# Second MLP: turns, fractions, sines and products over 1024 columns at once instead of twice 512

## The edit

Each of the four element-wise operations of a step is issued once over both blocks of the pair, [128, 2, 512], instead of once per block, and the counts of the semaphores between them follow. The product still raises its semaphore by 2 per pair, in one go at its end. `behind_first`, which had stood between the two fractions, now stands ahead of the one.

```diff
             def turns_of(j, r):
                 act.wait_ge(h_up, j + 1)
-                for h in range(2):
-                    nc.scalar.activation(turns[:, h, :], banks_of(r)[:, h, :], ACT.Copy,
-                                         bias=QUARTER).then_inc(turns_done, 1)
+                nc.scalar.activation(turns, banks_of(r), ACT.Copy, bias=QUARTER).then_inc(turns_done, 1)
...
             def cos_of(j, r):
-                for h in range(2):
-                    act.wait_ge(frac_done, j * 2 + (h + 1))
-                    frac = fracs[:, r % 2, h, :]
-                    nc.scalar.activation(frac, frac, ACT.Sin, scale=TWO_PI_BELOW).then_inc(cos_done, 1)
+                act.wait_ge(frac_done, j + 1)
+                frac = fracs[:, r % 2, :, :]
+                nc.scalar.activation(frac, frac, ACT.Sin, scale=TWO_PI_BELOW).then_inc(cos_done, 1)
...
-            def frac_of(j, r, h):
-                dve.wait_ge(turns_done, j * 2 + (h + 1))
-                nc.vector.scalar_tensor_tensor(fracs[:, r % 2, h, :], banks_of(r)[:, h, :], QUARTER, turns[:, h, :],
+            def frac_of(j, r):
+                dve.wait_ge(turns_done, j + 1)
+                nc.vector.scalar_tensor_tensor(fracs[:, r % 2, :, :], banks_of(r), QUARTER, turns,
                                                op0=ALU.add, op1=ALU.subtract).then_inc(frac_done, 1)
-            def prod_of(j, r, h):
-                if h == 0 and not (isinstance(j, int) and j < 2):
+            def prod_of(j, r):
+                if not (isinstance(j, int) and j < 2):
                     dve.wait_ge(lo2, j * 2 - 2)
-                dve.wait_ge(cos_done, j * 2 + (h + 1))
-                nc.vector.tensor_tensor(two(hid, r)[:, h, :], fracs[:, r % 2, h, :], banks_of(r)[:, h, :],
-                                        ALU.mult).then_inc(prod2_done, 1)
+                dve.wait_ge(cos_done, j + 1)
+                nc.vector.tensor_tensor(two(hid, r), fracs[:, r % 2, :, :], banks_of(r),
+                                        ALU.mult).then_inc(prod2_done, 2)
             def step2(t, r, behind_first=None, ahead_of_prod=None, at_end=None):
                 j = t * TWOS + r
-                frac_of(j, r, 0)
                 if behind_first:
                     behind_first()
-                frac_of(j, r, 1)
+                frac_of(j, r)
                 if ahead_of_prod:
                     ahead_of_prod()
-                prod_of(j, r, 0)
-                prod_of(j, r, 1)
+                prod_of(j, r)
```

## The program it belongs to

```python
out = np.einsum('bshk,bskhg->bshg', w, x_unf)          # x: 8192 x 192
gate = 1.0 / (1.0 + np.exp(-(x @ w_gate)))             # first MLP, 192 -> 1536
x = gate * (x @ w_val) @ w_out                         # 1536 -> 192
h = x @ w_in                                           # second MLP, 192 -> 2048
g = h * np.cos(h)
y = g @ w_out                                          # 2048 -> 192
```

## Baseline

| | before |
|---|---|
| time, median of 3 | 1213.35 us |
| profiled execution: time, span | 1213.56 us, 1211.3 us |
| TensorE (PE) busy | 1189.9 us, 98% |
| VectorE (DVE) busy | 906.6 us, 75% |
| ScalarE (ACT) busy | 743.5 us, 61% |
| GpSimd (POOL) busy | 369.6 us, 31% |
| chain that ended last | PE 95%, DVE 3%, DMA 1% |

### Profiler output for the unedited kernel

One profiled execution on the slowest core, in us unless ns is written; L12 is line 12 of the kernel. 1 busy time (PEld: TensorE's weight loads), 2 busy tenths in 40 slices (PEclk: granted clock), 3 DMA queues, 4 the chain that ended last, 5 costly groups with the idle time before them and its releaser, 6 DMA issues.

```text
span 1211.3 us, 28386 instructions
## 1 busy us (share of the span) xinstructions
PE 1189.9 (98%) x10792; PEld 1012.1 (84%) x10792; DVE 906.6 (75%) x1397; ACT 743.5 (61%) x1280; POOL 369.6 (31%) x297
## 2 busy tenths in 40 slices
PE   5999999999999999999999999999999999999998
PEld 4778998888888899888888888888888888888886
DVE  8988898888888888888757666666666666666665
ACT  4544545444554445454468777777777777777776
POOL 4400000000000000000035555555555655555553
PEclk9999999999999999999999999999999999999999
DMA  8214221222202221121412212210222222022200
GB/s 222 76 64 112 85 86 35 76 58 84 80 31 70 73 84 50 61 58 52 130 55 79 67 53 65 65 52 26 65 65 58 59 65 63 19 60 65 65 2 27
DMA packets 29158, 80.62 MB, mean 67 GB/s; under 512 B 2500, under 2 KB 17474, under 8 KB 28992
## 3 DMA queue, kind: packets, MB, share of 16 engines
q1 hardware_dynamic: 29120, 80.08, 22.8%
HBM read 49.40 MB, written 18.87 MB: 56 GB/s over the span
## 4 chain that ended last, share of the span: by engine, by line
PE 95%; DVE 3%; DMA 1%; issue 0%; ACT 0%; SPq 0%; DVEq 0%
PE up L920 53%; PE acc L924 42%; PE up L984 1%; DMA xs<-in_x_dram 1%; PE up L995 1%; DVE gl L738 0%; DMA xS<-xT 0%; DVE acc L853 0%; DVE hid L722 0%; DVE tap_b L849 0%; DVE tap_a L849 0%; DVE xT L665 0%; DVE xT L667 0%; DVE mixed L623 0%; DVE tsum L631 0%
## 5 line engine op out<-in xcount | busy, mean ns | idle before, releaser
L382 POOL TENSOR_TENSOR gl<-hid,gh 128x512 fp32r<-128x512 f32 x252 | 321.2, 1296 | 231.6 <-ACT gh L511 231.6
L765 DVE SCALAR_TENSOR_TENSOR tapw<-up,tapw 128x512 f32<-128x512 f32 x256 | 166.1, 686 | 103.5 <-ACT tapw L504 103.4
L920 PE MATMUL up<-xS,w1h 64*128 64x512 f32 x1152 | 237.9, 386 | 0.0
L773 DVE TENSOR_TENSOR hid<-tapw,up 128x512 f32<-128x512 f32 x256 | 164.4, 684 | 80.6 <-ACT tapw L518 80.3
L504 ACT ACTIVATE tapw<-up 128x512 int32<-128x512 f32 x256 | 139.0, 595 | 133.1 <-PE up L920 133.0
L465 ACT ACTIVATE hid<-up 128x512 f32<-128x512 f32 x192 | 114.9, 598 | 169.7 <-PE up L920 169.7
L478 ACT ACTIVATE gh<-hid 128x512 fp32r<-128x512 f32 x192 | 121.5, 633 | 137.6 <-DVE hid L722 137.1
L920 PE MATMUL up<-xT,w1h 64*128 64x512 f32 x1152 | 197.0, 387 | 2.4 <-ACT xT L421 0.9
L924 PE MATMUL acc<-gh,wo 64*128 64x512 f32 x1152 | 198.0, 389 | 0.0
L375 POOL TENSOR_TENSOR w2l<-raw,w2h 128x384 fp32r<-128x384 f32 x8 | 8.1, 1018 | 565.9 <-ACT w2h L405 565.9
L722 DVE TENSOR_TENSOR hid<-hid,up 128x512 f32<-128x512 f32 x192 | 131.3, 684 | 65.7 <-ACT hid L465 64.7
(11 more groups left out here) (108 smaller groups left out, 1964.9 us busy)
## 6 DMA issues: line engine op xcount, KB each, us to landing
xs<-in_x_dram SPq DMA_DIRECT2D x14, 960.0 KB
first_mlp_out<-outs SPq DMA_DIRECT2D x16, 768.0 KB, 3.3
xT<-first_mlp_out SPq DMA_DIRECT2D x16, 768.0 KB, 5.2
xS<-first_mlp_out SPq DMA_DIRECT2D x32, 384.0 KB, 7.2
xS<-xT SPq DMA_DIRECT2D x30, 384.0 KB, 4.9
out_dram<-outs SPq DMA_DIRECT2D x16, 384.0 KB, 2.6
raw<-in_moe_w_in_dram SPq DMA_DIRECT2D x16, 96.0 KB, 3.6
xs<-in_moe_w_out_dram SPq DMA_DIRECT2D x1, 1536.0 KB, 8.7
```

Of the source, the lines that this page charges most:

```text
L382: nc.gpsimd.tensor_tensor(gl[:, r, :], hid[:, r, :], gh[:, r, :], ALU.subtract).then_inc(lo2, 1)
L765: nc.vector.scalar_tensor_tensor(fracs[:, r % 2, h, :], banks_of(r)[:, h, :], QUARTER, turns[:, h, :], op0=ALU.add, op1=ALU.subtract).then ...
L773: nc.vector.tensor_tensor(two(hid, r)[:, h, :], fracs[:, r % 2, h, :], banks_of(r)[:, h, :], ALU.mult).then_inc(prod2_done, 1)
L920: return nc.tensor.matmul(up[:, bank, :], w[low][rows, k, cols], x_part[rows, u, part, :], start=n == 0, stop=n == PASSES - 1)
```

## On the chip

New time over old: 1.0103, so slower.

The changed kernel took 1225.99 us (median of 4 runs, 1224.29 to 1226.59) against 1213.24 us before: 12.75 us more, a ratio of 1.0103 with a 95% interval of 1.0091 to 1.0114. It is slower, as forecast, but by 12.75 us in place of 7.5, and 1.5 us above the upper end of the stated range.

A forecast was written before the change was run, and what follows sets the result against it. TensorE was taken to set the pace of the second MLP (95% of the chain that ended last). Boundaries 3.7 + start 0.5 + tail 3.3 = 7.5 us slower, giving 1220.8 us, range 1216.3 to 1224.5.

The forecast's parts named there:

- Saving on ScalarE and VectorE buys nothing: Second MLP's four element-wise operations: widening saves under 0.1 us per operation, on engines that do not bound the kernel.
- Inside a tile the longer chain fits: Steps inside a tile: the longer chain costs nothing, since TensorE asks for the product only two steps later.
- The chain takes 4.75 us: Start of turns to end of product: 1.06 + 1.22 + 1.10 + 1.22 us and about 0.15 us handing over.
- Each tile boundary costs 0.25 us, 3.7 us in all: At 15 tile boundaries: product ends about 900.31 us, weight loads ahead of the transposes start late, about 0.25 us each.
- The start costs 0.5 us: Start of the second MLP: loses about 0.5 us in the same way as the tile boundaries.
- The tail costs 3.3 us: Serial end: copy about 1.3 us later, last pair's chain about 2.0 us longer, so the end moves about 3.3 us.

## Review

### Why the prediction was right in kind and too small

The main cause is the overlap that was lost at the places where TensorE waits for a pair. The wide operations let each of the four begin only when the whole pair is through the one ahead; from the start of the turns to the end of the product a step before the tile boundary takes 4.73 us in place of 3.94. With the four operations issued per block again ("in halves") in 21 of the 128 steps, and wide in the other 107, the kernel took 1213.15 us against 1213.04 us before (ratio 0.9999, 0.9989 to 1.0008), so the 12.75 us lie in those 21 steps: the first four, the one ahead of each tile boundary, and the last two.

The prediction's points:

- **Saving on ScalarE and VectorE buys nothing: right.** VectorE's busy time went from 906.6 to 892.3 us and ScalarE's from 743.5 to 738.4, and no step became shorter.
- **Inside a tile the longer chain fits: right.** Between the places named below TensorE loses 0.00 us per step.
- **The chain takes 4.75 us: right.** 4.73 us, with 1027, 1223, 1063 and 1221 ns for turns, fraction, sine and product; the operations are 0.06 us shorter in all than was estimated, and the handing over is about 0.19 us in place of 0.15.
- **Each tile boundary costs 0.25 us, 3.7 us in all: the step that failed, with the next two.** The boundary was measured against the transposes, as if their weight loads were the first to wait. In TensorE's program the wait stands one pair of products earlier, ahead of the low-part products whose weights were loaded 0.23 us before the transposes' (899.89 and 900.12 us in the trace before). Against that load the forecast end of the product, 900.31 us, is 0.42 us late. Each boundary lost 0.41 us, 6.1 us in all; the load behind the wait had come 4.33 us after the start of the turns and came 4.86 us after it. With one product pair put ahead of the wait the kernel took 1223.61 us, and a boundary lost about 0.28 us; with halves in the one step ahead of each boundary it lost 0.00 and the kernel took 1220.57 us.
- **The start costs 0.5 us: too small.** The place was named, but the 0.5 us was worked out from no row: the first pairs are late one behind the other, and the start lost 1.75 us in several pieces (0.41, 0.25, 0.16, 0.25, 0.29, 0.25 and 0.10 us are the larger ones in the timeline).
- **The tail costs 3.3 us: right for the chain, but a term was missing.** From the turns of the last but one pair to the last pair's products it took 12.09 us in place of 8.77, which is 3.3 us more. The wait of 3.26 us that this puts into TensorE was not asked what it does to the clock: behind it the granted clock was 0.52, the lower of its two levels (1.2 of 2.4 GHz) for nearly all of the next 3.2 us, and the products behind it lost another 1.6 us. With 11 matmuls whose results are not used in that wait, the clock stayed at 1.00 and the kernel took 1224.35 us, 1.6 us less. With halves in the last two steps the end lost 0.04 us and the kernel took 1220.8 us. The Trainium skill, page "TensorE: Matmul & The Clock Gate", section "What's actually happening", says that "the default state is throttled, and activity releases the throttle"; that the clock fell in the idle wait, and not where matmuls filled it, agrees.

So the sum was 3.7 + 0.5 + 3.3 = 7.5 us, and the trace has 6.1 + 1.75 + 4.9 = 12.8 us: 2.4 us too little at the boundaries, 1.25 at the start, 1.6 for the clock. The clock's part is not the same in every run: the fastest of the four, 1224.29 us, lies inside the stated range, and its mean granted clock of 0.999 suggests that it lost little or nothing there. No trace shows that run.

That the wide operations cost something in every step, by their work on PSUM or otherwise, is refuted: 107 wide steps cost nothing that can be measured. That the output sum moved ahead of step 3's fraction was the boundary's cost is refuted too: it stayed there when step 2 alone was put back into halves, and the boundaries lost 0.00 us.

### What to carry to other kernels

In this kernel wider operations on engines that are not the bottleneck saved nothing and lengthened the chain of one piece of work; the price was paid only at the start, the end and the tile boundaries, where the bottleneck waits for that piece. So count those places and look up the first instruction behind each wait in program order, weight loads included. The Trainium skill, page "Perfetto Trace Analysis", section "Optimizing Scalar/DVE Operations", says the same from the other side: if Scalar and Vector are not saturated but cause bubbles on other engines, breaking up instructions may let work finish sooner; here 21 split steps of 128 gave back all of 12.75 us. Where an edit puts a wait of some 3 us into TensorE, price the matmuls behind it at half clock as well (here 1.6 us).

### What the runs showed of the hardware

- Behind a wait of 3.26 us in TensorE the granted clock was 0.52 over the next 3.2 us; with halves in the one step ahead of each boundary, behind a wait of 3.40 us, it was 0.50 over both of the next stretches of 3 us (a tail of 4.89 and one of 5.80 us). Whether it falls each time is not shown. Of the changed kernel's own runs the fastest, 1224.29 us, had a granted clock of 0.999 over its span, and the others, 1225.93 to 1226.59 us, had 0.995 to 0.997. That the clock makes this spread is likely but not shown: only one of the four, that of 1225.93 us, has a trace.
- Where ScalarE and VectorE raised the semaphores between them by two per pair, the next operation started 0.10 us behind the one ahead, where it was 0.03 with a raise by one (fraction behind turns, medians of 126 and 128). With the raise by two a separate wait instruction of 17 or 21 ns stands ahead of the operation, and with the raise by one none stands ahead of a fraction or a sine. Over two links this made the chain 0.13 us and a boundary 0.2 us longer. The Trainium skill, page "Trainium Kernel Development and Optimization", section "Key Constraints", says that compute semaphores must be raised by 1. The runs with 2 completed, and they paid for it: with the last two steps in halves the kernel took 1224.00 us with raises by two, and 1220.80 us with raises by one.
